# The bridge from attention to the expert layers: logits order, column halves, spare products and chunked weight replacement

**Trace summary.** The page is one execution under the profiler, slowest core; times in us unless marked ns, Lnnn a source line. Parts: engine busy times, 40 slices in busy tenths (PEclk is TensorE's granted clock), DMA queues, the critical chain, the costliest instruction groups (busy, mean ns, idle before and its releaser), DMA issues.

```text
span 536.7 us, 12117 instructions
## 1 busy us (share of the span) xinstructions
PE 497.5 (93%) x4247; PEld 404.7 (75%) x4247; DVE 366.3 (68%) x1030; ACT 345.1 (64%) x757; POOL 94.4 (18%) x222
## 2 busy tenths in 40 slices
PE   2799989999999978878999999999999999999997
PEld 1566667766676642232478999999999999999997
DVE  5677666777667665130699897776877768777783
ACT  1778778777787730000599987766777677767750
POOL 1454444444544421230000000000000000000000
PEclk9999999999999986979999999999999999999999
DMA  6599994474544483999700101101101001011011
GB/s 246 229 401 410 398 407 155 133 272 154 187 135 137 158 308 138 376 387 386 259 1 0 41 1 41 40 0 39 39 0 39 2 37 39 0 39 39 0 40 40
DMA packets 26024, 77.19 MB, mean 144 GB/s; under 512 B 2432, under 2 KB 2432, under 8 KB 23424
## 3 DMA queue, kind: packets, MB, share of 16 engines
q1 hardware_dynamic: 21792, 64.10, 32.5%
q10 hardware_dynamic: 4192, 12.58, 6.1%
HBM read 70.39 MB, written 6.29 MB: 143 GB/s over the span
## 4 chain that ended last, share of the span: by engine, by line
PE 66%; DVE 7%; ACT 7%; DMA 6%; POOL 4%; issue 4%; SPq 4%; DVEq 0%; ACTq 0%; POOLq 0%
PE bank L1485 14%; PE bank L1484 14%; PE bank L1486 14%; ACT probs L958 6%; POOL probs L426 4%; PE bank L1456 4%; PE bank L1192 4%; PE bank L1181 4%; SPq L378 3%; DMA qkv_s<-qkv_dram 3%; DMA wo_raw<-w_out_dram 3%; PE bank L1390 2%; PE bank L1232 1%; PE bank L1207 1%; DVE probs L515 1%
## 5 line engine op out<-in xcount | busy, mean ns | idle before, releaser
L958 ACT ACTIVATE probs<-probs,nmax 128x232 f32<-128x232 f32 (+1 forms) x192 | 88.6, 463 | 52.4 <-DVE nmax L515 52.4
L426 POOL TENSOR_SCALAR probs<-probs,rden 128x232 f32<-128x232 f32 (+1 forms) x192 | 82.5, 448 | 107.6 <-DVE rden L524 107.6
L1484 PE MATMUL bank<-t_hi,s_hi 128*128 128x256 f32 x352 | 98.7, 280 | 0.0
L1485 PE MATMUL bank<-t_lo,s_hi 128*128 128x256 f32 x352 | 98.6, 280 | 0.0
L1486 PE MATMUL bank<-t_hi,s_lo 128*128 128x256 f32 x352 | 98.5, 280 | 0.0
L1066 ACT ACTIVATE g_s<-bank 128x1024 f32<-128x1024 f32 x48 | 49.0, 1023 | 30.5 <-PE bank L1456 30.5
L515 DVE CUSTOM_DVE_ANT_0 probs<-bank,bias 128x232 f32<-128x232 f32 (+1 forms) x192 | 61.6, 377 | 9.8 <-PE bank L1181 8.9
L1095 ACT ACTIVATE s_hi<-s 128x512 fp32r<-128x512 f32 x88 | 55.1, 626 | 19.1 <-DVE s L893 14.7
L1484 PEld LDWEIGHTS bank<-t_hi,s_hi 128*128 128x128 f32 x352 | 66.5, 189 | 0.0
L1485 PEld LDWEIGHTS bank<-t_lo,s_hi 128*128 128x128 f32 x352 | 66.4, 189 | 0.0
L1486 PEld LDWEIGHTS bank<-t_hi,s_lo 128*128 128x128 f32 x352 | 66.4, 189 | 0.0
(11 more groups left out here) (187 smaller groups left out, 998.0 us busy)
## 6 DMA issues: line engine op xcount, KB each, us to landing
qkv_s<-qkv_dram SPq DMA_DIRECT2D x16, 1028.0 KB, 7.1
qkv_s<-qkv_dram SPq DMA_DIRECT2D x16, 704.0 KB, 4.4
w_s<-w_dram ACTq DMA_DIRECT2D x5, 2048.0 KB, 13.4
w_s<-w_dram SPq DMA_DIRECT2D x6, 1024.0 KB, 9.7
out_dram<-o_stage SPq DMA_DIRECT2D x24, 256.0 KB, 2.0
w_a<-w_dram SPq DMA_DIRECT2D x9, 512.0 KB, 8.7
wo_raw<-w_out_dram SPq DMA_DIRECT2D x4, 1024.0 KB, 14.2
w_pre<-w_dram ACTq DMA_DIRECT2D x1, 2048.0 KB, 24.6
```

Of the source, the lines that this page charges most:

```text
L426: last = pool.tensor_scalar(probs[:, v % 2, m, a, 0:w], probs[:, v % 2, m, a, 0:w], rden[:, v % 2, m, a:a + 1], 1.0, ALU.mult, ALU.mult)
L958: act.activation(probs[:, v % 2, m, a, 0:w], probs[:, v % 2, m, a, 0:w], ACT.Exp, bias=nmax[:, v % 2, m, a:a + 1], scale=-1.0, accum_out=d ...
L1484: pe.matmul(OUT[n], hi, W_HI[n](at_f), start=(c == 0 and f == 0 and n in (0, 2, 4, 5)), stop=False, skip_group_check=True)
L1485: pe.matmul(OUT[n], hi, W_LO[n](at_f), start=False, stop=False, skip_group_check=True)
```

**Timings so far.**

| what | value |
|---|---|
| time of the profiled execution | 538.73 us |
| its span | 536.7 us |
| TensorE busy | 497.5 us (93%) |
| VectorE busy | 366.3 us (68%) |
| ScalarE busy | 345.1 us (64%) |
| granted TensorE clock, mean | 0.98 |
| HBM read | 70.39 MB |
| last attention logits (`share`) start | 195.83 us |
| si_t products (L1367) | 205.51 us, for 1.93 us |
| first expert layer starts | 207.81 us |
| first w1 replacement is issued | 213.34 us |
| second feed-forward layer's first product (L1456) | 265.78 us |

**Task.**

```python
x = attn(q, k, v)                  # 4 batches, 8 heads, 768 tokens, head 64; local window 96 + 8 global keys
x = x.transpose(0, 2, 1, 3).reshape(3072, 512)
# soft mixture of experts: 8 experts x 4 slots
logits = x @ phi                   # 3072 x 32
d = softmax(logits, axis=0)        # over the tokens
slot_input = (d.T @ x).reshape(8, 4, 512)
for e in range(8):
    slot_out[e] = relu(slot_input[e] @ w1[e]) @ w2[e]   # w1 512 x 1024, w2 1024 x 512
x = softmax(logits, axis=1) @ slot_out.reshape(32, 512)
# second feed-forward layer
out = relu(x @ w_in) ** 2 @ w_out  # w_in 512 x 2048, w_out 2048 x 512
```

**Modification.**

- After the last attention step the last `share` product goes to a bank of its own, ahead of the last two transposes, and VectorE adds it to `log_t` at once. The last natural-order tile is copied by ScalarE.
- The exponential waits for one step of the maxima less; `new_neg` is used where `run_neg` was, which has the same value.
- The three `memset`s of banks 4 to 6 are gone.
- Dispatch is by column halves (both token tiles of columns 0 to 255, then of 256 to 511, in two banks) where it was by token tiles; each half is added to `slot_acc` by itself, and the first two si_t products wait for the first alone.
- Seven spare products (`spare`, 128x128, into bank 6, read by nobody) stand between the steps of the chain.
- The first expert layer runs by chunks of the input (c outside, column half n inside). After each of the four chunks of group 0 the three w1 tiles' same chunk is loaded for group 1, where it was after each column half; group 1 waits per chunk.

```diff
-            for n, m in enumerate(("l1_0_half", "l1_0")):
+            for c, m in enumerate(("l1_0_0", "l1_0_1", "l1_0_2", "l1_0")):
                 sp.wait_ge(mid_pe, pe_at[m])
                 for j in range(1, 4):
-                    cols = slice(n * 512, (n + 1) * 512)
-                    sp.dma_start(w1_s[j][:, :, cols], w1_v[4 + j, :, :, cols]).then_inc((w1_in, w1_half)[n][j], 16)
+                    sp.dma_start(w1_s[j][:, c, :], w1_v[4 + j, :, c, :]).then_inc(w1_part[c], 16)
...
             add_sums(LAST)
-            own(dve.memset(bank[4][:, :], 0.0), S2)
-            own(dve.memset(bank[5][:, :], 0.0), S2)
-            mark(dve.memset(bank[6][:, :], 0.0), "zero")
             dve.wait_ge(mid_act, act_at["weight"])
             dve.wait_ge(sums_run, BATCH)
             mark(dve.tensor_tensor(w_sum, weight, run_sum, ALU.mult), "w_sum")
+            pe("slots_0")
+            mark(add_slots(bank[3][:, 0:HD], slice(0, HD)), "slot_acc_0")
...
-            pe("slot_in")
-            mark(add_slots(bank[3], slice(0, D)), "slot_acc")
+            pe("slots_1")
+            mark(add_slots(bank[7][:, 0:HD], slice(HD, D)), "slot_acc_1")
...
+                act.wait_ge(maxed, b * 4 + 2)
+                act.sem_inc(waits_act, 1)
+                act.activation(disp_t[SG, :], log_t[SG, :], ACT.Exp, bias=new_neg, accum_out=bat_sum).then_inc(disp_exped, 1)
                 act.wait_ge(maxed, b * 4 + 3)
                 act.sem_inc(waits_act, 1)
-                act.activation(disp_t[SG, :], log_t[SG, :], ACT.Exp, bias=new_neg, accum_out=bat_sum).then_inc(disp_exped, 1)
                 act.activation(rescale, shift, ACT.Exp).then_inc(disp_exped, 1)
...
-            pe.wait_ge(nat_copied, BATCH * NAT_PER_BATCH + 1)
+            def spare(*at):
+
+                for n in at:
+                    pe.matmul(bank[6][:, n * P:(n + 1) * P], ones[:, :], ident[:, :])
+
+            if windowed:
+                pe.wait_ge(xt_copied, BATCH * STEPS + 1)
+                mark(share(PAIRS - 1, [(STEPS - GRP + g) % 4 for g in range(GRP)], bank[4][:, 0:2 * P]), "share")
+                for m in range(2):
+                    last = pe.transpose(bank[5][:, m * P:(m + 1) * P], x_t[:, (STEPS - 1) % 4, m * P:(m + 1) * P], ident[:, :])
+                mark(last, "nat")
+                spare(0)
+                dve("log_t")
+            else:
+                pe.wait_ge(nat_copied, BATCH * NAT_PER_BATCH + 1)
             mark(back(bank[0], log_t), "log_back")
-            pe.wait_ge(maxed, BATCH * 4)
-            mark(pe.transpose(bank[1][0:1, 0:GS], run_neg, ident[SG, SG]), "max_t")
+            spare(1)
+            pe.wait_ge(maxed, LAST * 4 + 2)
+            mark(pe.transpose(bank[1][0:1, 0:GS], new_neg, ident[SG, SG]), "max_t")
+            spare(2, 3)
             pe.wait_ge(disp_exped, LAST * 2 + 1)
             mark(back(bank[2], disp_t), "disp_back")
+            spare(0)
...
-            mark(dispatch(bank[3], X_LAST, 0, slice(0, D)), "slot_half")
+            for t in range(2):
+                last = dispatch(bank[3][:, 0:HD], X_LAST, t, slice(0, HD))
+            mark(last, "slots_0")
             dve("w_sum")
             mark(pe.matmul(bank[1][SG, 256:257], fold3[SG, :, :].rearrange("p g s -> p (g s)"), w_sum), "den")
-            mark(dispatch(bank[3], X_LAST, 1, slice(0, D)), "slot_in")
-
-            dve("slot_acc")
+            for t in range(2):
+                last = dispatch(bank[7][:, 0:HD], X_LAST, t, slice(HD, D))
+            mark(last, "slots_1")
+            spare(1)
+
+            dve("fold_n")
             for c in range(DC):
+                if c == DC // 2:
+                    dve("slot_acc_1")
                 last = pe.matmul(bank[2][:, c * SLOTS:(c + 1) * SLOTS], slot_acc[SG, c * P:(c + 1) * P], fold_n[SG, :])
             mark(last, "si_t")
+            spare(2)
...
-                for n in range(2):
-                    for c in range(DC):
+                for c in range(DC):
+                    for n in range(2):
                         for j in range(4):
...
                             last = pe.matmul(bank[4 + n][32 * j:32 * j + SPE, :], si_t[:, c, SPE * e:SPE * (e + 1)],
                                              w1_of(g, j)[:, c, n * 512:(n + 1) * 512], start=(c == 0), stop=(c == DC - 1),
                                              tile_position=(0, 32 * j))
-                    mark(last, f"l1_{g}" + ("_half" if n == 0 else ""))
+                    mark(last, f"l1_{g}" + ("" if c == DC - 1 else f"_{c}"))
```

More of the change, by code:

```diff
@@ L235, in build @@
         w1_c_in = sem("w1_c_in")
-        w1_half = [sem(f"w1_half{j}") for j in range(4)]
+        w1_part = [sem(f"w1_part{c}") for c in range(DC)]
         w2_in = [sem(f"w2_in{j}") for j in range(4)]
@@ L264, in build @@
         out_v = out.rearrange("(t p) n -> t p n", p=P)
[L267 to L271, removed]
+        PE_M = ["share", "nat"] * windowed + ["log_back", "max_t", "disp_back", "max_b", "slots_0", "den", "slots_1", "si_t",
+                "l1_0_0", "l1_0_1", "l1_0_2", "l1_0", "ht_0", "l2_0", "st_0", "parts_0", "parts_1", "parts_2", "parts_3",
+                "l1_1_0", "l1_1_1", "l1_1_2", "l1_1", "ht_1", "l2_1", "st_1", "mix", "m0", "m1", "m2", "m3"]
+        ACT_M = ["x_nat"] * windowed + ["weight", "relu_0", "relu_1", "mix_gh"]
+        DVE_M = ["log_t"] * windowed + ["max_row", "disp", "neg_diff", "w_sum", "slot_acc_0", "fold_n", "slot_acc_1", "si_t", "comb_rec",
                  "relu_0", "h_t_0", "so_0", "so_t_0", "comb_t_0", "comb_t_1", "comb_t_2", "comb_t_3",
@@ L366, in _ @@
             if not windowed:
-                sp.wait_ge(mid_pe, pe_at["slot_in"])
+                sp.wait_ge(mid_pe, pe_at["slots_1"])
                 load_win(3)
-            for n, m in enumerate(("l1_0_half", "l1_0")):
+            for c, m in enumerate(("l1_0_0", "l1_0_1", "l1_0_2", "l1_0")):
                 sp.wait_ge(mid_pe, pe_at[m])
                 for j in range(1, 4):
-                    cols = slice(n * 512, (n + 1) * 512)
-                    sp.dma_start(w1_s[j][:, :, cols], w1_v[4 + j, :, :, cols]).then_inc((w1_in, w1_half)[n][j], 16)
+                    sp.dma_start(w1_s[j][:, c, :], w1_v[4 + j, :, c, :]).then_inc(w1_part[c], 16)
             sp.wait_ge(mid_pe, pe_at["l2_0"])
@@ L548, in copy_nat, with add_share @@
                     last.then_inc(nat_copied, 1)
-            def add_share(b, p):
+            def add_share(b, p, part=SHARE):
                 if p == 0:
@@ L555, in add_share @@
                     return dve.tensor_copy(log_t[SG, :], SHARE[SG, :])
-                return dve.tensor_tensor(log_t[SG, :], log_t[SG, :], SHARE[SG, :], ALU.add)
+                return dve.tensor_tensor(log_t[SG, :], log_t[SG, :], part[SG, :], ALU.add)
             def copy_logits(b, back):
@@ L567, in add_slots, with slot_maxima @@
                 return dve.scalar_tensor_tensor(slot_acc[SG, cols], slot_acc[SG, cols], rescale, part[SG, :], ALU.mult, ALU.add)
-            def slot_maxima(b):
-                dve.wait_ge(nat_copied, b * NAT_PER_BATCH + (1 + NAT_PER_BATCH))
-                dve.sem_inc(waits_over, 1)
+            def slot_maxima(b, own_wait=False):
+                if not own_wait:
+                    dve.wait_ge(nat_copied, b * NAT_PER_BATCH + (1 + NAT_PER_BATCH))
+                    dve.sem_inc(waits_over, 1)
                 dve.tensor_reduce(bat_max, log_t[SG, :], axis=AX.X, op=ALU.max).then_inc(maxed, 1)
@@ L608, in _ @@
                         step(b, s, True)
-                for s in range(STEPS, STEPS + 4):
+                for s in range(STEPS, STEPS + 3):
                     step(LAST, s, True)
@@ L688, in _ @@
             count[0] = 0
-            slot_maxima(LAST)
+            if windowed:
+                pe("share")
+                dve.wait_ge(nat_copied, BATCH * STEPS)
+                mark(add_share(LAST, PAIRS - 1, bank[4][:, 0:2 * P]), "log_t")
+                dve.wait_ge(mid_dve, dve_at["log_t"])
+            slot_maxima(LAST, windowed)
             dve.wait_ge(iotas, 6)
@@ L698, in _ @@
             pe("max_b")
-            mark(dve.tensor_tensor(neg_diff, bank[1][SG, 128:129], run_neg, ALU.subtract), "neg_diff")
+            mark(dve.tensor_tensor(neg_diff, bank[1][SG, 128:129], new_neg, ALU.subtract), "neg_diff")
             add_sums(LAST)
-            own(dve.memset(bank[4][:, :], 0.0), S2)
-            own(dve.memset(bank[5][:, :], 0.0), S2)
-            mark(dve.memset(bank[6][:, :], 0.0), "zero")
             dve.wait_ge(mid_act, act_at["weight"])
@@ L1030, in mark @@
                 ins.then_inc(mid_act, 1)
+            if windowed:
+                act.wait_ge(mid_pe, pe_at["nat"])
+                mark(act.activation(x_nat[:, X_LAST + TILES - 2:X_LAST + TILES, D - P:D],
+                                    bank[5][:, 0:2 * P].rearrange("p (t n) -> p t n", t=2), ACT.Copy), "x_nat")
             slot_exps(LAST)
@@ L1214, in weigh_values, with share @@
```

(51 more changed lines are left out.)

**Outcome.** Change in run time: -1.6%.

The kernel after takes 530.09 us (median of 4 runs, 529.93 to 530.55) against 539.39 us for the kernel before (median of 4, 538.17 to 539.53). The ratio is 0.9835, 95% interval 0.9821 to 0.9849, so the change makes the kernel 9.3 us faster.

What follows compares the result with a forecast made beforehand. A serial chain from attention to the first expert layer, with weight loads hanging on it, was the bound. Chain plus at most 1.4 us gave 4.1 us (clock falls) to about 8 us (holds); 6.3 us taken: 533.0 us, range 530.0 to 536.5.

Steps and rivals of the forecast that it cites:

- how much of the clock is kept: From the last attention step through the first expert layer: clock expected to hold for most of the stretch, gain near 6.3 us.
- the shorter chain: Between the last attention step and the first expert layer: waits, clears and late slot sums removed, some 2.8 us.
- if the clock held: Dispatch passes and si_t products lose nearly half, first layer falls from 8.95 to 7.09 us: up to 4.7 us more.
- at most 1.4 us behind the loads: Near the mix products: behind the weight loads the compute chain is only 1.4 us shorter, capping the gain from earlier loads.
- The bank clears: In the chain before the first expert layer: w_sum no longer waits for the clears, 0.4 us.
- a start 5 to 8 us sooner: Weight loads start after a quarter of the first layer, on an earlier chain; DMA engines idle at most 8.4 us.
- The column halves of the dispatch: Half the slot sums and half the 1.93 us si_t products no longer follow the last dispatch half: about 1 us.
- The way to the other side: Spare products delay chain steps and the clock falls, also in later stages, costing 3 us more than they give: 541 us; slower 0.03.
- the last logits' own place: After the last attention step: last logits no longer wait behind a 0.42 us copy and two transposes, about 1.3 us.

**Why the prediction was right, and where its middle was off.**

The time, 530.09 us, lies on the side that was forecast and at the very edge of the range of 530.0 to 536.5 us: 0.1 us less would have been outside. The middle, 533.0 us, was 2.9 us too high.

The "bridge" below is the chain of short steps from the end of attention to the first expert layer. Instants are counted from the start of the last copy into `x_t`, which ends attention, since attention itself ends some 2 us late in some executions of any of the kernels ("late attention").

**The main cause.** TensorE's clock stays at 1.00 over the bridge and the first expert layer, where it had fallen to 0.50, and the chain of steps is shorter as well. From the last x_t copy to the end of the first layer it took 13.32 + 8.95 = 22.3 us, and it now takes 7.92 + 7.09 = 15.0 us, 7.3 us less. Another 1.3 us is gained later. TensorE's wait of 0.51 us for group 1's w2 is gone, and so are the 0.8 us by which ScalarE's work on the output weights (`wo_hi`) ended after the mix products that it also has to copy. This fits the 8.5 us between the two profiled spans. Most of the rest of the measured 9.3 us is scatter of the kernel before, whose profiled execution was among its faster ones (538.73 us, against medians of 539.02 to 539.48 us in the four sets of runs).

The runs divide these 8.5 us. With the spare products put in and the three bank clears taken out, and nothing else of the change, the kernel before took 533.67 us: its clock held in the profile, and 5.2 us of span were gone. The reordered chain, with w1 still replaced by column halves, came to 531.46 us, 1.7 us of span more. Replacing w1 by chunks gave the last 1.6 us, to 530.09 us. The loads move with the chain, because they are issued as the first layer proceeds. The first replacement is issued 9.0 us sooner after the last x_t copy, and with column halves kept it was still 7.2 us sooner.

**The step that was mis-sized: how much of the clock is kept.** The prediction reckoned 2.8 us for the shorter chain, up to 4.7 us more if the clock held, and at most 1.4 us behind the loads. It put this at about 8 us if the clock held throughout and 4.1 us if it fell, and took 6.3 us, between the two. Its own terms add up to 8.9 us for a held clock, closer to what came than the "about 8". With the change the clock held through the whole bridge in both profiles of this kernel (1.00 from 196 us to the end of the first layer). The sum up to the end of the first layer was nearly right: 2.8 + 4.7 = 7.5 us, measured 7.3 us. In the stage that follows the clock did fall, to 0.65 from 222 to 231 us, as it does in the kernel before (0.62 from 231 to 240 us).

**Without the spare products the clock is not kept every time.** With them left out of the kernel after, the median rose to 532.67 and 534.33 us in two series. In one profile the clock held and nothing was lost in the bridge (7.91 us to the first layer); in another it fell to 0.50, and the bridge and first layer took 4.4 us longer. Part of the higher medians is also the late attention, and the runs do not part the two. With the spare products put into the kernel before, clears and all, the times scattered from 535.0 to 539.6 us around 537.19 us. With the clears taken out as well, the executions agree within 0.6 us, much as those of the kernel after do (0.6 and 0.7 us). So the spare products and the missing clears are enough to hold it, as far as four executions and one profile show; the reordered chain is not needed for that.

**The bank clears were worth more than the 0.4 us set for them.** Leaving them out of the kernel before won 2.2 us (536.80 us). By the profile 0.7 us of it was that the second dispatch pass started sooner, and 1.2 us that the clock was back at 1.00 sooner. Whether the missing pause brought it back is not shown, since in that profile the clock also fell later, ahead of the place of the clears. With the spare products also in, leaving the clears out won 3.5 us more (537.19 to 533.67 us): 1.4 us, by the profile, for the second dispatch pass, which waited behind them, and the rest again with the clock. The prediction added its terms one by one, and this term depends on the clock.

**"Behind the loads at most 1.4 us" was right.** With the chunked replacement alone put into the kernel before, 1.2 us were won by the profile (538.05 us), and ScalarE's copy of the mix products (`mix_gh`) then waited for these and not for the output weights. With the chunks alone taken out of the kernel after, 1.6 us were lost in the span (531.46 us). The same part is worth about as much at either end, since loads and computing stand close together: in the kernel after, computing came last by 0.2 us in one profile, and the loads came last in the other.

**The loads moved further than stated.** The forecast was a start 5 to 8 us sooner, out of at most 8.4 us of idle DMA time. The start came 9.0 us sooner. The second block of output weights lands 8.8 us sooner after the last x_t copy in one profile of the kernel after and 8.4 us in the other, so the bound of 8.4 us held but for 0.4 us. The rate of the stream is not the same throughout: parts of the new stretch run at 407 to 418 GB/s and others at 293 to 336 GB/s, against 387 GB/s before.

**The column halves of the dispatch were a small term.** With dispatch by token tiles put back the first layer starts 0.69 us later and the span ends 0.5 us later, while the times (530.52 us) cannot be told apart.

**The way to the other side did not occur.** It had the spare products stand in the way of chain steps and fail to hold the clock, for 541 us. With the clock held, the bridge takes 7.92 us with them and 7.91 us without.

What was not tried: the last logits' own place, undone alone. The trace shows `share` 0.86 us and the sum into log_t 1.2 us sooner after the x_t copy, and no run separates their share of the end from the other reordered steps, which together with the dispatch by column halves gave the 1.7 us.

**What to carry to other kernels.**

On a serial chain of short steps, treat TensorE's clock as part of the chain's length: here a held clock, with three clears out of the way, came with 5.2 of the 8.5 us, and the three clears of 0.48 us, priced at 0.4 us of waiting, were worth 2.2 us. Run such a stretch several times before judging, because one profile with the clock held says nothing of the next execution. Spare products that stand only in waits cost nothing here; with them the executions of a series lay 0.6 and 0.7 us apart, without them 5.0 and 2.9 us. When weights stream beside the chain, ask first what starts the stream. Here it hangs on the chain, so a shorter chain moved both: with the w1 replacement still by column halves the change had already won 7.9 us (539.37 to 531.46 us), while the earlier replacement alone won 1.3 us (538.05 us). Then look at which of the two waits last at the point where they meet.

**What the runs showed of the hardware that was not expected.**

- The clock can be kept or lost by the same program in the same place. Without the spare products, two hardly different stretches (1.03 and 1.11 us of TensorE work in 2 us) were followed by a clock of 1.00 in one execution and 0.50 in the other.
- A fall can be short. With the clears left out of the kernel before, the clock went from 0.50 to 1.00 and again to 0.51 between 200 and 210 us, in stretches of 2 us.
- A wait for keys and queries near 80 us that was 2.2 us instead of 1.5 us long was followed by a clock of 0.84 on average from 80 to 90 us and moved the end of attention by 2.0 us, more than the 0.7 us by which the wait was longer.
- With w1 replaced by chunks of the input, the DMA engines moved 336 and 293 GB/s in the stretches from 206 and 208 us, at a busy share of 0.97 and 1.00, and 285 and 305 GB/s in a second profile of the same kernel; with column halves it was 392 GB/s at 208 us at a share of 1.03. The cause was not tested.
